# Experts 1 to 7 by pairs of token tiles, their first products as Strassen's seven block products

## What was changed

Experts 1 to 7 are worked by pairs of token tiles: pair (4, 5) goes through all 14 halves of experts, then pair (2, 3), then (0, 1). One half of one expert for one pair is a unit, 42 in all. A unit has two slots; a slot makes two chunks of hidden features for both tiles.

Weights A (2 chunks by 3 feature blocks) times tokens B (3 blocks by 2 tiles): the 2 by 2 by 2 part is done as seven block products in Winograd's form, and the third feature block by four ordinary ones. A block product is still three matmuls. A slot has 11 block products, and 4 groups of second products of 9 matmuls each between them; the second products are those of the slot before.

The combined weights S1 to S5 are made on VectorE in every unit and split by ScalarE and GpSimd (10 blocks for 6 raw ones), so the weights of an expert's half are loaded and split once per pair of tiles, three times in all. The combined tokens T1 to T4 are made once per pair. Raw x is stored to DRAM during the attention and loaded again per pair. Three partial sums of each slot are copied out of PSUM by ScalarE and added back by VectorE. The second layer takes the tiles in the reverse order. TensorE's loop body is now two units (276 matmuls), where it was two tiles of a pass (144).

TensorE's part, with its waits:

```diff
+        def slot(i, e, half, f, opening=False):
+            u = unit_of(i, e, half)
+            v = 2 * u + f
+            def product(bank, w, x, start=False):
+                x_h, x_l = x_form(xhi, i, x), x_form(xlo, i, x)
+                pe.matmul(bank[:, :], w_form(uhi, half, w, f), x_h, start=start, stop=False, skip_group_check=True)
+                pe.matmul(bank[:, :], w_form(uhi, half, w, f), x_l, start=False, stop=False, skip_group_check=True)
+                return pe.matmul(bank[:, :], w_form(ulo, half, w, f), x_h, start=False, stop=True, skip_group_check=True)
+            def beside(cell):
+                if not (opening and f == 0):
+                    down(*before(u, f), half if f else 1 - half, cell, opening and f == 1)
+            if f == 0:
+                pe.wait_ge(mo["up_lo"], UP_CHUNKS * (u + 1))
...
+                pe.wait_ge(mo["lo12"], v)
+            product(h_ps, A11, B11, start=True).then_inc(mo["up_parts"], 1)
+            if not (opening and f == 0):
+                pe.wait_ge(mo["made21"], v)
+            product(p_ps, A12, B21, start=True)
+            product(p_ps, A13, B31).then_inc(mo["up_parts"], 1)
...
+            beside(0)
+            pe.wait_ge(mo["copied"], KEPT * v + FIRST_KEPT)
+            product(h_ps, S2, T2).then_inc(mo["up_parts"], 1)
+            pe.wait_ge(mo["made11"], v + 1)
+            product(p_ps, S3, T3, start=True).then_inc(mo["up_parts"], 1)
+            beside(1)
+            pe.wait_ge(mo["copied"], KEPT * v + SECOND_KEPT)
+            product(h_ps, S1, T1)
+            product(h_ps, A23, B32).then_inc(mo["up_parts"], 1)
+            beside(2)
+            pe.wait_ge(mo["made22"], v + 1)
+            product(h_ps, S4, B22)
+            product(h_ps, S5, B32).then_inc(mo["up_parts"], 1)
+            pe.wait_ge(mo["copied"], KEPT * v + SEVENTH_KEPT)
+            product(p_ps, A22, T4)
+            product(p_ps, A23, B31).then_inc(mo["up_parts"], 1)
+            beside(3)
+
+        for i in range(PAIRS):
+            pe.wait_ge(mo["x_lo"], DC * (i + 1))
+            for half in range(2):
+                for f in range(2):
+                    slot(i, 1, half, f, opening=i == 0 and half == 0)
+            with pe.Fori(2, N_EXP) as e:
+                for half in range(2):
+                    for f in range(2):
+                        slot(i, e, half, f)
```

VectorE's part of a slot, which ScalarE's copies and relus run beside:

```diff
+        def slot(i, e, half, f, opening=False, ending=False, second=None, came_from=None):
...
+                low_of(1, sum21, "lo21", "hi21", v)
+            dve.wait_ge(mo["up_parts"], STATES * v + ALL_IN_Z)
+            dve.wait_ge(mo["copied"], KEPT * v + FIRST_KEPT)
+            dve.tensor_tensor(sum11, p_ps[:, :], sum11, ALU.add).then_inc(mo["made11"], 1)
+            if not (opening and f == 0):
+                low_of(3, sum22, "lo22", "hi22", v)
+            low_of(0, sum11, "lo11", "hi11", v + 1)
+            next_x(0)
+            if f == 0 and not opening:
...
+                    weigh_y(i, e if half else e - 1, 1 - half, u - 1, 0)
+            dve.wait_ge(mo["up_parts"], STATES * v + ALL_IN_X)
+            dve.wait_ge(mo["copied"], KEPT * v + SEVENTH_KEPT)
+            dve.tensor_tensor(sum22, h_ps[:, :], sum22, ALU.add).then_inc(mo["made22"], 1)
+            next_x(1)
+            if f == 0 and not ending:
+                weight_forms(u + 1, 1 - half)
+            if f == 1 and second == half == 0 and i + 1 < PAIRS:
+                token_forms(i + 1)
+            low_of(2, h_ps[:, :], "lo12", "hi12", v + 1)
+            dve.wait_ge(mo["up_parts"], STATES * v + LAST_IN_Z)
+            dve.tensor_tensor(sum21, p_ps[:, :], sum21, ALU.add).then_inc(mo["made21"], 1)
+            next_x(2)
+            if f == 0 and not opening:
...
+                    weigh_y(i, e if half else e - 1, 1 - half, u - 1, 1)
+        def token_forms(i):
+            def raw(n):
+                return x_form(xraw, i, n)
+            dve.wait_ge(mo["x_loaded"], 32 * (i + 1))
+            dve.tensor_tensor(raw(T3), raw(B22), raw(T1), ALU.subtract).then_inc(mo["x_chain"], 1)
+            dve.wait_ge(mo["x_chain"], 4 * i + 1)
+            dve.tensor_tensor(raw(T1), raw(T1), raw(B11), ALU.subtract).then_inc(mo["x_chain"], 1)
...
```

More of the change, by code:

```diff
@@ L68 @@
 EARLY = NT - 1
+PAIRS = NT // 2
+UNITS = 2 * (N_EXP - 1)
+ALL_UNITS = PAIRS * UNITS
+ALL_SLOTS = 2 * ALL_UNITS
+WB = 2 * P
+W_FORMS, UP_RAW = 10, 6
+A11, S3, A12, A22, A13, A23, S1, S2, S4, S5 = range(W_FORMS)
+B11, B21, B31, T1, B22, B32, T2, T3, T4 = range(9)
+UP_CHUNKS = W_FORMS * WB // TILE
+DOWN_CHUNKS = CH * D_MODEL // TILE
+FIRST_IN_X, ALL_IN_Z, SECOND_IN_X, SEVENTH_IN_Z, ALL_IN_X, LAST_IN_X, LAST_IN_Z = range(1, 8)
+STATES = LAST_IN_Z
+FIRST_KEPT, SECOND_KEPT, SEVENTH_KEPT = range(1, 4)
+KEPT = SEVENTH_KEPT
+STAGED = 2
 AHEAD = NG // 2
@@ L426, in spread_pass, with weights_of @@
[L426 to L438, removed]
+        def weights_of(e, t):
+            return pdram[t * SUB:(t + 1) * SUB, e:e + 1, :].rearrange("t e p -> e t p").broadcast_to([P, SUB, P])
@@ L791, in mm1 @@
                     pe.wait_ge(s["wlo_done"], (e * 2 + half) * NT + NT // 2)
-                if mode <= SUMMED and j == 0:
+                if j == 0:
                     pe.wait_ge(s["x1_done"], x_order(tp * 2 + k))
@@ L857, in _ @@
         tps = yps[0][2]
[L859 to L867, removed]
@@ L868, in _, with turn_weights @@
-        with pe.Fori(2, N_EXP - 1) as e:
-            for half in range(2):
[L870 to L880, removed]
+        def turn_weights():
+            pe.wait_ge(s["sunk"], SINKHORN + 1)
+            pe.transpose(tps[:, 0:P], prob[:, 0:16, :].rearrange("p t e -> p (t e)"), ident[:, :]).then_inc(s["pt_done"], 1)
+            pe.transpose(tps[0:64, P:2 * P], prob[:, 16:24, :].rearrange("p t e -> p (t e)"), ident[:, :]).then_inc(s["pt_done"], 1)
@@ new lines, in down @@
+        def down(u, f, half, cell, opening=False):
+            row, k = cell % 2, cell // 2
+            j = row * 2 + f
+            pe.wait_ge(mo[("lo11", "lo21", "lo12", "lo22")[cell]], 2 * u + f + 1)
+            if cell == 0 and f == 0:
+                pe.wait_ge(mo["down_lo"], DOWN_CHUNKS * (u + 1))
+                if opening:
+                    pe.wait_ge(s["pt_read"], 2)
+            for d in range(DC):
+                y = yps[k][d][:, :]
+                first, last = f == 0 and row == 0, f == 1 and row == 1
+                if first and opening:
+                    pe.wait_ge(s["y_evac"], 6 + 2 * NT * DC)
+                elif first:
+                    pe.wait_ge(mo["y_weighed"], 6 * (u - 1) + 3 * k + d + 1)
+                w_h = dhi[half][:, j * D_MODEL + d * P:j * D_MODEL + (d + 1) * P]
+                w_l = dlo[half][:, j * D_MODEL + d * P:j * D_MODEL + (d + 1) * P]
+                pe.matmul(y, w_h, hhi[:, cell, :], start=first, stop=False)
+                pe.matmul(y, w_h, hlo[:, cell, :], start=False, stop=False)
+                mm = pe.matmul(y, w_l, hhi[:, cell, :], start=False, stop=last)
+                if last:
+                    mm.then_inc(mo["y_out"], 1)
+            if not last:
+                mm.then_inc(mo["used"], 1)
@@ L1252, in tile @@
                         x_hi(t + 3)
[L1253 to L1262, removed]
@@ L1264, in _ @@
-        tile(0, 0, NT // 2 - 1, 1, None, False, "early")
-        act.wait_ge(s["neg_done"], 1)
+                if half == 1 and t == 3 and j in (1, 2):
+                    for chunk in range(2 * j - 2, 2 * j):
+                        up_hi(0, 0, chunk)
+                if half == 1 and t == 4:
+                    if j == 0:
+                        up_hi(0, 0, 4)
+                    else:
+                        form_hi(0, j - 1)
+                if half == 1 and t == 5 and j < DOWN_CHUNKS:
+                    down_hi(0, 0, j)
@@ L1266, in _ @@
+        tile(0, 0, NT // 2 - 1, 1, True)
+        act.wait_ge(s["pmax_done"], 2)
         act.activation(prob[:, :, :], prob[:, :, :], ACT.Exp, bias=pm[:, 2:3]).then_inc(s["exp_done"], 1)
         act.preload_act_table(ACT.Sin)
-        expert_pass(0, 1, "early")
-        with act.Fori(1, N_EXP - 1) as e:
-            for half in range(2):
-                expert_pass(e, half)
-        expert_pass(N_EXP - 1, 0)
-        expert_pass(N_EXP - 1, 1, "second layer")
+        for t in range(NT):
+            tile(0, 1, t // 2, t % 2, True)
@@ new lines, in relu_of, with late_hi22, slot @@
+        def relu_of(cell, came, name):
+            act.activation(hhi[:, cell, :], came, ACT.Relu).then_inc(mo[name], 1)
+        def late_hi22(v):
+            act.wait_ge(mo["made22"], v)
+            relu_of(3, sum22, "hi22")
+        def slot(i, e, half, f, opening=False, ending=False, second=None):
+            u = unit_of(i, e, half)
+            v = 2 * u + f
+            u1, f1 = before(u, f)
+            u2, f2 = before(u1, f1)
+            after_first, after_second = not opening or f == 1, not opening
+            if after_first:
+                if after_second:
```

(121 more changed lines are left out.)

441 lines of the change are left out of this document (284 added, 157 removed).

## The computation

```python
def _moe_ref(x, w_gate, w1, w2):          # after the attention; x is 3072 x 384
    ...
    out = np.zeros((N, D))
    for e in range(E):                     # 8 experts
        h = np.maximum(x @ w1[e], 0.0)     # 384 -> 1024
        ye = h @ w2[e]                     # 1024 -> 384
        out += P[:, e:e + 1] * ye
    return out

def _moe2_ref(x, w_in, w_out):             # the second layer
    h = x @ w_in                           # 384 -> 2048
    g = h * np.cos(h)
    return g @ w_out                       # 2048 -> 384
```

## The kernel as it stood

| | |
|---|---|
| time, median of 3 executions | 2217.38 us (2217.02 to 2218.14) |
| span of the profiled execution (its own time is not recorded apart) | 2213.9 us |
| granted TensorE clock, mean over the span | 0.985 |
| PE (TensorE matmul) busy | 2169.7 us, 98%, 15885 matmuls |
| PEld (TensorE weight load) busy | 1793.8 us, 81% |
| DVE (VectorE) busy | 1019.6 us, 46% |
| ACT (ScalarE) busy | 702.7 us, 32% |
| POOL (GpSimd) busy | 507.2 us, 23% |
| DMA, mean over the span | 44 GB/s |
| chain that ended last | PE 91%, DVE 6%, issue 1%, ACT 1% |

### Profiler output for the unedited kernel

The page is one execution under the profiler, slowest core; times in us unless marked ns, Lnnn a source line. Parts: engine busy times, 40 slices in busy tenths (PEclk is TensorE's granted clock), DMA queues, the critical chain, the costliest instruction groups (busy, mean ns, idle before and its releaser), DMA issues.

```text
span 2213.9 us, 41130 instructions
## 1 busy us (share of the span) xinstructions
PE 2169.7 (98%) x15885; PEld 1793.8 (81%) x15885; DVE 1019.6 (46%) x1724; ACT 702.7 (32%) x1197; POOL 507.2 (23%) x409
## 2 busy tenths in 40 slices
PE   8798999999999999999999999999999999999999
PEld 7777778888888888888888888888888888888887
DVE  8898726432322323223223232232322347777777
ACT  4655543111111111111111111111111237666665
POOL 1000010045332322323323233232332330000000
PEclk6899999999999999999999999999999999999999
DMA  5434332021111111111111101111111100000001
GB/s 140 121 91 119 104 117 74 24 54 43 29 33 29 29 40 36 32 30 28 33 28 28 47 28 33 28 30 32 28 35 42 29 24 15 15 15 15 0 15 71
DMA packets 83116, 97.74 MB, mean 44 GB/s; under 512 B 6848, under 2 KB 68608, under 8 KB 83008
## 3 DMA queue, kind: packets, MB, share of 16 engines
q1 hardware_dynamic: 83008, 96.18, 16.0%
HBM read 82.69 MB, written 8.75 MB: 41 GB/s over the span
## 4 chain that ended last, share of the span: by engine, by line
PE 91%; DVE 6%; issue 1%; ACT 1%; DMA 0%; SPq 0%; DVEq 0%; ACTq 0%
PE h L774 7%; PE h L776 7%; PE h L775 7%; PE p_h L774 7%; PE p_h L776 7%; PE p_h L775 7%; PE am_y L812 4%; PE am_y L813 4%; PE am_y L814 4%; PE cy_y_y L812 4%; PE cy_y_y L813 4%; PE cy_y_y L814 4%; PE o_y L812 2%; PE o_y L813 2%; PE state_y L814 2%; PE state_y L812 2%
## 5 line engine op out<-in xcount | busy, mean ns | idle before, releaser
L1384 POOL TENSOR_TENSOR acc<-acc,py 128x512 f32 (+1 forms) x252 | 324.1, 1318 | 746.2 <-DVE py L1732 746.2
L1244 ACT ACTIVATE hhi<-h 128x512 fp32r<-128x512 f32 x182 | 109.0, 599 | 769.7 <-PE h L776 769.7
L1695 DVE SCALAR_TENSOR_TENSOR hlo<-h,hhi 128x512 fp32r<-128x512 f32 x182 | 125.9, 692 | 473.5 <-ACT hhi L1244 473.5
L1695 DVE SCALAR_TENSOR_TENSOR hlo<-p_h,hhi 128x512 fp32r<-128x512 f32 x182 | 125.8, 691 | 404.3 <-ACT hhi L1244 404.3
L1346 POOL TENSOR_TENSOR wlo<-stage,whi (+1 forms) x114 | 146.8, 1289 | 630.1 <-ACT whi L1089 605.2
L774 PE MATMUL p_h<-xhi,whi 128*128 (+1 forms) x690 | 269.1, 390 | 0.6 <-DVE scr L1792 0.6
L774 PE MATMUL h<-xhi,whi 128*128 (+1 forms) x690 | 268.9, 390 | 0.0
L776 PE MATMUL h<-xhi,wlo 128*128 (+1 forms) x690 | 268.7, 389 | 0.0
L776 PE MATMUL p_h<-xhi,wlo 128*128 (+1 forms) x690 | 268.7, 389 | 0.0
L775 PE MATMUL p_h<-xlo,whi 128*128 (+1 forms) x690 | 268.6, 389 | 0.0
L775 PE MATMUL h<-xlo,whi 128*128 (+1 forms) x690 | 268.6, 389 | 0.0
(11 more groups left out here) (279 smaller groups left out, 3820.6 us busy)
## 6 DMA issues: line engine op xcount, KB each, us to landing
stage<-wcat SPq DMA_DIRECT2D x38, 768.0 KB, 4.4
pb<-p_scratch SPq DMA_DIRECT2D x84, 256.0 KB, 4.7
kq<-kqt SPq DMA_DIRECT2D x48, 192.0 KB, 3.5
v<-vrow SPq DMA_DIRECT2D x24, 192.0 KB, 3.7
kb<-krow SPq DMA_DIRECT2D x24, 192.0 KB, 3.8
acc<-yT SPq DMA_DIRECT2D x144, 32.0 KB, 2.3
kT<-kta SPq DMA_DIRECT2D x20, 192.0 KB, 4.3
acc<-y_scratch SPq DMA_DIRECT2D x5, 768.0 KB, 4.7
```

Source lines behind the costliest of these rows:

```text
L1244: act.activation(hhi[:, j, :], hps[j % 2][:, 0:TILE], ACT.Relu).then_inc(s["hhi_done"], 1)
L1384: pool.tensor_tensor(y, y, py[:, d, :], ALU.add).then_inc(s["added"], 1)
L1695: dve.scalar_tensor_tensor(out=hlo[:, j, :], in0=hps[j % 2][:, 0:TILE], scalar=0.0, in1=hhi[:, j, :].bitcast(F32), op0=ALU.max, op1=ALU.su ...
```

## Expected

TensorE was taken to bound experts 1 to 7; 57 us saved by 252 fewer matmuls, less 13 us given back, left 44 us of gain and about 2173 us, 8 times in 10 between 2160 and 2200 us.

## Timing with the edit

The kernel now needs 0.66% more time.

The changed kernel takes 2232.73 us (2231.08 to 2233.44), the kernel before beside it 2217.76 us (2217.02 to 2219.76): the ratio is 1.0066, 95% interval 1.0052 to 1.0080. It is slower by 15 us, where 44 us of gain were forecast.

A forecast was written before the change was run, and what follows sets the result against it.

The forecast's parts named there:

- The saving: Experts 1 to 7: 3 matmuls fewer in each of 84 slots, 252 at 0.2265 us, 57 us off TensorE's path.
- about 1 us to spare at the tightest, the second sum: Within a slot: nine matmuls (2.04 us) precede each awaited copy or sum of 0.6 to 0.7 us; tightest spare about 1 us.
- five small weight forms: VectorE's operations making combined weights in each unit, counted within its load of some 17 us against TensorE's 31.3 us.
- the forecast's 0.69 us for a rest: VectorE's load per unit: 8 rests, priced like sums and weighings at about 0.69 us each.
- The changes of pair: Two changes between token-tile pairs, where GpSimd also weighs expert 0: about 3 us given back together.
- The opening: The first slot, with no second products to hide behind: about 3 us given back.
- The stall for the combined tokens: Next pair's token forms, four operations of 1.76 us before a rest TensorE needs: about 2 us of stall, twice.
- Entering the second layer: At the step into the second layer, where TensorE was busy 99.22 of 100 us: about 3 us given back.
- The way to the other side: Copy, sum, relu, rest overrun second products: 0.8 us in each of 84 slots, 67 us, so 2240 us; slower given 0.08.
- a longer loop body that TensorE fetches anew: TensorE's loop in the expert phase: fetching the longer body would cost like the 2240 us case; no chance of its own.

## Looking back

### Why the prediction was wrong

The prediction was 2173 us, within 2160 to 2200; the kernel took 2232.73 us, 15 us slower than before.

**The saving was sized rightly.** 252 matmuls at 0.2265 us are 57 us. With TensorE's waits out of the way, putting a twelfth product back into each of the 84 slots cost 54 us in the expert phase of the traces and 58 us by the ratios of the medians.

**The step that failed: "about 1 us to spare at the tightest, the second sum".** This was the room found behind the copies and sums for which TensorE waits within a slot. It counted "five small weight forms" in VectorE's load, the additions that make the combined weights, but never placed them in VectorE's order. They stand between the second sum and the rest of the third block, for which the next slot's first product waits. Even where they stand they would have fitted at close to their own 0.42 us. They took 1.4 to 1.5 us, four of five, because they read two operands from SBUF while GpSimd's operations of 1.3 to 1.5 us, which read SBUF too, ran beside them. That made them 6.2 us where about 2 us would do, and TensorE waited 1.03 us for the rest in nearly every unit: 38.3 us in all, and about 44 us with the slower starts behind each wait. The seven-product form had saved 1.36 us in each unit of two slots, and the loop of units ran at 32.45 us against the 32.6 us of the same work before. That is the main cause: of the 57 us, about 44 were lost behind five additions.

Four runs show it. With the five additions moved to GpSimd, into its idle time, the kernel took 2184.79 us and the wait was gone. With the additions left in place but GpSimd's three subtractions beside them replaced by copies on ScalarE, four of the five fell to 0.42 us and the kernel took 2179.25 us. With two of the five put behind the rest it took 2189.57 us. And with one product done twice ahead of the wait, 28.5 us more work for TensorE, the time didn't rise at all (2229.04 us; about 5 us of the room came from shorter stops and less half clock at the opening and the changes of pair).

That it is the second operand in SBUF shows in the changed kernel's trace. From 470 to 1780 us the rests with both operands in SBUF took 0.68 to 0.69 us in the 119 cases with no GpSimd operation beside them, and 0.78 to 1.69 us in the 119 cases with one. The rests, sums and weighings that take one operand from PSUM stayed under 0.70 us in either case. In experts 1 to 7 of the kernel before every rest was of that second kind, so those rows could not give this price; the change moved three rests in four to the first kind, and the forecast's 0.69 us for a rest was too low as well (0.92 us in the mean).

The Trainium skill has this in SBUF — State Buffer, under Who interferes with whom: a VectorE instruction with two inputs in SBUF contends with a GpSimd instruction that reads SBUF, and, under SBUF: two separate sides, whichever of the two starts first holds what they share for its whole instruction. By that rule the additions would last about as long as GpSimd's operation beside them, and the trace agrees: 1.40 to 1.52 us beside operations of 1.3 to 1.5 us, 0.42 us alone. To the letter one addition and one subtraction would take 0.42 + 1.30 = 1.72 us between them; 1.47 us was measured, so a part of each passes beside the other. The page also says that a VectorE instruction with at most one input in SBUF, outside its two-port modes, doesn't contend; the sums and weighings, which take one operand from PSUM, kept 0.69 us.

**The changes of pair were mis-sized.** 3 us were given to both; they cost 14.0 us. GpSimd weighs expert 0's part of the new pair there ahead of the low weights that TensorE needs, and TensorE stood still for 4.03 us, twice; the granted clock fell to its lower level, 1.2 GHz, before it started again, and stayed there for 6.8 us each time. With that order turned round, on top of the additions moved to GpSimd, the two waits went, and the expert phase was 12.8 us shorter in the trace (2184.79 us before that step, 2173.21 us after it; 0.985 and 0.9809 of the kernel before beside each).

**The opening was mis-sized too.** 3 us were given to the first slot; up to the end of the half clock at the start of the second unit the opening cost 10.5 us, 4.2 of them a wait for GpSimd's low weights, behind weighings whose own data came late. Making the low weights first as well, on top of the two steps above, shortened the expert phase by 4.2 us in the trace (2173.21 us before that step, 2170.47 us after it, a difference not clear of noise).

**Two terms were over-sized.** The stall for the combined tokens was given 2 us twice; 0.6 us showed after one change of pair. Its price of 1.76 us an operation was read from operations three times as large. Three of the four did take 1.66 us, but beside GpSimd, by the same contention: the nearness is luck. Entering the second layer was given 3 us; TensorE's two waits there came to 1.9 us, 0.8 us more than before.

**The attention wasn't in the sum.** The changed kernel came to the end of the attention 4.9 us later. Among eight kernels with this attention that moment lay anywhere from 296.6 to 302.6 us, in step with how long the clock was at its lower level. With its six stores put into the kernel before, that took 1.0010 times its own time (1.0000 to 1.0020), so at most a part is theirs.

**The way to the other side was named in part, and given 0.08.** It was that the chain of copy, sum, relu and rest through three engines overruns the second products in each slot, for 2240 us. The rest did come too late, but once per unit, and not by the chain's own length: it was held up by additions that are no part of the chain. That the time came near 2240 us is luck. The other way named, a longer loop body that TensorE fetches anew, cost nothing that shows: with the additions on GpSimd and the same loop body TensorE started a matmul every 0.2264 us. With all three orders mended (the additions on GpSimd, the low weights first at the changes of pair and in the opening) the kernel took 2170.47 us, 0.9801 of the kernel before (0.9784 to 0.9818): the forecast fits a kernel that differs from the changed one only in who does five additions, and in what order GpSimd works.

### What to carry to other kernels

When work moves off the bounding engine, write out the order of each in-order engine around every result that the bounding engine waits for, and price what stands ahead of it by who runs beside it: here an operation of VectorE with two operands in SBUF cost its own time only while GpSimd was idle. Look also at which operands the change moves from PSUM to SBUF, since a price taken before the move no longer holds. Put such work where the other of the two engines waits, or behind the result that is wanted. A saving of 4% of a unit's work is lost to a single late operation per unit, and the test for that is cheap: give the bounding engine more work ahead of the wait and see whether the time rises.

### What the runs showed of the hardware

- VectorE's 128x256 addition of two SBUF operands took 0.42 us alone and 1.40 to 1.52 us beside GpSimd's 128x512 operations. GpSimd's lost less: 1.30 us for its subtraction where VectorE had no such additions beside it, 1.47 us where it had.
- VectorE's 128x512 rest took 0.69 us with both operands in SBUF and GpSimd idle, and 0.78 to 1.69 us beside GpSimd; with one operand in PSUM it took 0.68 to 0.69 us either way.
- The same 128x256 addition on GpSimd took 0.74 us with no such VectorE operation beside it, and 1.19 us in the median for the two of the five that had nearly a whole VectorE rest with both operands in SBUF beside them.
- A stop of TensorE of 1.0 us, every 32.4 us, left the granted clock at full speed; with stops of 3.0 to 4.1 us at the changes of pair it was at half for 6.8 us, for 3.4 us or not at all.
